# The first network's layer down by seven block products in superchunks two and three, from combined split weights kept in device memory

**Profiler page.** The page is one execution under the profiler, slowest core; times in us unless marked ns, Lnnn a source line. Parts: engine busy times, 40 slices in busy tenths (PEclk is TensorE's granted clock), DMA queues, the critical chain, the costliest instruction groups (busy, mean ns, idle before and its releaser), DMA issues.

```text
span 1016.9 us, 18062 instructions
## 1 busy us (share of the span) xinstructions
PE 992.6 (98%) x6084; PEld 911.7 (90%) x6084; DVE 757.7 (75%) x1533; ACT 543.4 (53%) x1161; POOL 575.5 (57%) x560
## 2 busy tenths in 40 slices
PE   5999999999999999999999999999999999999998
PEld 4777777779999999999999999999889988899887
DVE  6788988878788768787676767687757977478543
ACT  5677777765543555544544445554445544455432
POOL 6977988956885039780168840498006960079200
PEclk9999999999999999999999999999999999999999
DMA  8344444312122212122212221222214122131122
GB/s 274 93 141 135 139 140 142 95 34 83 63 67 80 63 63 82 64 73 65 71 63 71 77 73 52 75 72 75 71 42 145 64 82 66 65 125 57 52 63 93
DMA packets 48267, 87.75 MB, mean 86 GB/s; under 512 B 5074, under 2 KB 14290, under 8 KB 48178
## 3 DMA queue, kind: packets, MB, share of 16 engines
q1 hardware_dynamic: 48178, 86.60, 27.2%
HBM read 77.28 MB, written 4.87 MB: 81 GB/s over the span
## 4 chain that ended last, share of the span: by engine, by line
PE 91%; DVE 5%; issue 2%; ACT 2%; DMA 1%; SPq 0%; POOL 0%; DVEq 0%
PE BK L1100 26%; PE BK L1102 26%; PE BK L1101 26%; PE OP L1069 5%; PE TP L1053 5%; PE SC L1038 3%; DVE PR L785 2%; PE SC L1039 1%; ACT PR L540 1%; DVE X L818 1%; DMA Qraw<-in_qT 1%; DVE PT L807 0%; ACT PR L560 0%; PE BK L1156 0%; DVE NM L785 0%
## 5 line engine op out<-in xcount | busy, mean ns | idle before, releaser
L1100 PE MATMUL BK<-XC,WU 128*128 128x384 f32 x840 | 281.8, 335 | 0.1
L1102 PE MATMUL BK<-XC,WU 128*128 128x384 f32 x840 | 280.7, 334 | 0.0
L1101 PE MATMUL BK<-XC,WU 128*128 128x384 f32 x840 | 280.7, 334 | 0.0
L405 POOL TENSOR_TENSOR ST<-ST 128x256 f32<-128x256 f32 x60 | 61.7, 1028 | 298.3 <-DMA ST<-in_w_up 298.0
L884 DVE TENSOR_TENSOR WU<-ST,WU 128x512 fp32r<-128x512 f32 x177 | 178.4, 1013 | 0.0
L1100 PEld LDWEIGHTS BK<-XC,WU 128*128 128x128 f32 x840 | 157.7, 188 | 1.3 <-issue 0.6
L1101 PEld LDWEIGHTS BK<-XC,WU 128*128 128x128 f32 x840 | 157.7, 188 | 0.3
L1102 PEld LDWEIGHTS BK<-XC,WU 128*128 128x128 f32 x840 | 157.7, 188 | 0.0
L681 ACT ACTIVATE WD<-WR 128x512 fp32r<-128x512 f32 x84 | 53.0, 631 | 169.0 <-PE BK L1102 169.0
L932 DVE TENSOR_TENSOR WD<-WR,WD 128x512 fp32r<-128x512 f32 x84 | 63.0, 750 | 104.4 <-ACT WD L681 104.4
L625 ACT ACTIVATE WU<-ST 128x512 fp32r<-128x512 f32 x177 | 116.8, 695 | 1.0 <-POOL ST L408 1.0
(11 more groups left out here) (112 smaller groups left out, 1948.7 us busy)
## 6 DMA issues: line engine op xcount, KB each, us to landing
ST<-in_w_up SPq DMA_DIRECT2D x120, 256.0 KB, 2.8
WR<-in_w_down SPq DMA_DIRECT2D x84, 256.0 KB, 2.6
Kraw<-in_kT SPq DMA_DIRECT2D x15, 576.0 KB, 4.2
Qraw<-in_qT SPq DMA_DIRECT2D x15, 576.0 KB, 6.1
out_rows<-HF SPq DMA_DIRECT2D x18, 256.0 KB, 2.1
QO<-QA SPq DMA_DIRECT2D x15, 288.0 KB, 6.3
Vt<-in_v SPq DMA_DIRECT2D x16, 256.0 KB, 2.9
Kraw<-in_kT SPq DMA_DIRECT2D x2, 288.0 KB, 3.5
```

Source lines behind the costliest of these rows:

```text
L405: pool.tensor_tensor(raw[:, 3], raw[:, 6], raw[:, 5], ALU.add).then_inc(s_done, 1)
L1100: pe.matmul(dst, w(0), x(0), start=start, stop=False, skip_group_check=skip_group_check)
L1101: pe.matmul(dst, w(0), x(1), start=False, stop=False, skip_group_check=skip_group_check)
L1102: return pe.matmul(dst, w(1), x(0), start=False, stop=stop, skip_group_check=skip_group_check)
```

**Old kernel.**

| what | value |
|---|---|
| time, median of 3 (lowest to highest) | 1016.14 us (1014.98 to 1017.49) |
| the profiled execution: its time, its span | 1018.68 us, 1016.9 us |
| granted TensorE clock | 0.999 of full speed |
| busy share: PE, DVE, ACT, POOL | 98%, 75%, 53%, 57% |
| share of PE in the chain that ended last | 91% |
| matmuls of the first network's layer down, all superchunks | 864, from 316.4 to 642.1 us |
| DMA traffic | 87.75 MB, mean 86 GB/s |

**Computes.**

```python
def _moe_ref(x, w_gate, w_val, w_out, rms_g):      # first network, hidden width 1536
    rms = np.sqrt(np.mean(x * x, axis=-1, keepdims=True) + 1e-06)
    xn = x / rms * rms_g
    g = xn @ w_gate
    silu = g * (1.0 / (1.0 + np.exp(-g)))
    val = xn @ w_val
    return (silu * val @ w_out)

def _moe2_ref(x, w_in, w_out):                     # second network, hidden width 2048
    h = x @ w_in
    g = h - np.tanh(h)
    return (g @ w_out)
```

**Patch.** In superchunks two and three the first network's layer down pairs hidden block m with m + 6 and the first chunk of tokens with the second, and computes the two by two block product with seven products. Each product is three steps of two hidden blocks, 12 matmuls of 384 columns to a step, 21 steps in all. Four sums of hidden blocks (three pieces each) are made in place by GpSimd, partly in units 4, 6 and 8, partly during the layer down; the four sums of `x` blocks for the next superchunk move from VectorE to GpSimd there. VectorE combines the results out of PSUM in ten additions, ScalarE copies four banks.

The seven combinations of weight blocks, split, are made once, during the layer down of superchunk one, which itself stays plain: six more staged units go through the same load, GpSimd sums, ScalarE high part and low part (here the third part on GpSimd), and are stored to device memory. In superchunks two and three each step loads its 512 KB of split weights from there into one of seven slots, which lie in the buffers of the layer up's weights, and ScalarE and VectorE split only the hidden blocks, three steps ahead. The second network and the attention are as before. Lines that only renumber semaphore counts are left out.

```diff
 MS_UNIT = 5
+PAIRS_K = M1 // 2
+DOWN = [(1, 0, 0, 0, True, None), (3, 0, 1, 2, True, 0), (2, 1, 0, 0, False, None), (0, 0, 1, 1, True, 1),
+        (4, 0, 0, 3, True, 2), (6, 1, 1, 2, False, None), (5, 1, 0, 3, False, 3)]
+TWO = PAIRS_K // 2
+STEPS_D = len(DOWN) * TWO
+H_SLOTS, W_SLOTS = 3, 7
+COMBINED = (1, 2)
+STAGED_AT = {0: 0, 1: 1, 3: 2, 5: 3, 7: 4, 8: 5, 10: 6}
+FIRST_XC_AT = {2: (0,), 4: (1, 2), 6: (3,), 9: (4, 5), 10: (6,)}
+STEP_XC_AT = {2: 0, 4: 1, 5: 2, 7: 3, 11: 4, 13: 5, 17: 6}
+STEP_WU_AT = 17
+HALF_SUM_AT = {4: 0, 6: 1, 8: 2}
...
         cum_dram = nc.dram_tensor("cum_scratch", (B * H, 2, S), F32, kind="Internal").ap()
+        pair_dram = nc.dram_tensor("pair_scratch", (7, TWO, P, 2, 2, 2 * P), F32, kind="Internal").ap()
...
+        HS = HW[:, 0:4 * SCW].rearrange("p (s c f) -> p s c f", s=2, c=2)
+        WD = HW[:, 4 * SCW:].rearrange("p (s c f) -> p s c f", s=2, c=2)
         WR = sb("WR", [P, 2, DM], F32)
-        WD = sb("WD", [P, 2, 2, DM], F32R)
...
         ROWS = HF[:, 8:12].rearrange("p a f -> p (a f)").rearrange("p (r f) -> p r f", f=DM)
+        H_SLOT = [HW[:, n * 2 * SCW:(n + 1) * 2 * SCW].rearrange("p (c k f) -> p c k f", c=2, k=2)
+                  for n in range(H_SLOTS)]
+        W_SLOT = ([WU0[:, :, 2 * n:2 * n + 2].rearrange("p c k f -> p c (k f)") for n in range(3)] + [WG[:]]
+                  + [WU1[:, :, 2 * n:2 * n + 2].rearrange("p c k f -> p c (k f)") for n in range(3)])
+        def half_h(i, half, kk):
+            m = i * PAIRS_K + 2 * kk
+            return HF[:, m:m + 2, half * CH:(half + 1) * CH]
...
+                if w == 2:
+                    sp.wait_ge(wu0_lo, 3)
+                elif w > 2:
+                    sp.wait_ge(wu_lo, lo_count(w - 2, 2))
+                    if is_pair(w - 2):
+                        sp.wait_ge(pair_lo, w - 2 - M1 + 1)
+                if is_pair(w):
+                    for k, at in ((w - M1, slice(1, 7, 5)), (w - M1 + PAIRS_K, slice(2, 6, 3))):
...
+            def store_pair(k, part):
+                w = M1 + k
+                if part == 0:
+                    sp.wait_ge(wu_hi, 3 * w)
+                else:
+                    sp.wait_ge(wu_lo, lo_count(w, 2))
+                    sp.wait_ge(pair_lo, k + 1)
+                sp.dma_start(pair_dram[:, k // 2, :, part, k % 2].rearrange("j p f -> p j f"),
+                             WU[w % 2][:, part].bitcast(F32)).then_inc(pair_out[w % 2], 16)
+            def load_step(x, n):
+                g = step(x, n)
+                if n == 0:
+                    for j in range(2):
+                        sp.wait_ge(pair_out[j], 2 * 16 * (PAIRS_K // 2))
+                if g >= W_SLOTS:
+                    sp.wait_ge(step_mm, g - W_SLOTS + 1)
+                if n < W_SLOTS and n != 3:
+                    sp.wait_ge(p_done, 7 * (unit(0, x, M1) - (1 if n < 3 else 0)))
+                q, kk = divmod(n, TWO)
+                sp.dma_start(W_SLOT[g % W_SLOTS].bitcast(F32), pair_dram[DOWN[q][0], kk].rearrange("p c k f -> p c (k f)")
...
-                for k in range(2, DEPTH[mlp]):
-                    load_deep(mlp, sc, k)
+                        load_unit(staged(u) + 2)
+                if x in COMBINED:
+                    for n in range(STEPS_D):
+                        load_step(x, n)
+                elif x == 0:
+                    load_deep(0, 0, 2)
+                    load_deep(0, 0, 3)
+                    load_deep(0, 0, 4)
+                    store_pair(0, 0)
+                    load_deep(0, 0, 5)
+                    store_pair(0, 1)
+                    load_unit(M1 + 2)
+                    store_pair(1, 0)
+                    load_deep(0, 0, 6)
+                    store_pair(1, 1)
+                    load_unit(M1 + 3)
+                    load_deep(0, 0, 7)
...
+            def pair_split(k):
+                w = M1 + k
+                pool.wait_ge(wu_hi, 3 * w)
+                pool.tensor_tensor(WU[w % 2][:, 1, PARTS[2]], ST[:, w % 2, PARTS[2]],
+                                   WU[w % 2][:, 0, PARTS[2]].bitcast(F32), ALU.subtract).then_inc(pair_lo, 1)
+            def sum_h(x, n, kk):
+                first, other, dst, after = (((0, 1), (0, 0), (0, 1), None), ((1, 1), (0, 1), (0, 1), 1),
+                                            ((0, 1), (0, 0), (0, 0), 0), ((1, 0), (0, 1), (1, 0), 2))[n]
+                if n < 2:
+                    pool.wait_ge(h_done, gated(unit(0, x, n * PAIRS_K + 2 * kk + 1) + 1))
+                if n > 0:
+                    pool.wait_ge(h_sum, half_sum(x, min(n - 1, 1), kk))
+                    pool.wait_ge(step_lo, step(x, after * TWO + kk) + 1)
+                    pool.nop(nofuse=True)
+                pool.tensor_tensor(half_h(*dst, kk), half_h(*first, kk), half_h(*other, kk), ALU.subtract
+                                   ).then_inc(h_sum, 1)
+            def sum_x(x, n):
+                dst, a, b = sum_of_x(x % NSC, n)
+                pool.wait_ge(xc_lo, 7 * (x - 1) + XC_SUM_AFTER[n] + 1)
+                pool.wait_ge(xc_sum, 4 * (x - 1) + n)
+                pool.tensor_tensor(dst, a, b, ALU.subtract).then_inc(xc_sum, 1)
             for x, (mlp, sc) in enumerate(PHASES):
                 for i in range(UNITS[mlp]):
                     u = unit(mlp, sc, i)
                     if u + 2 < UP_ALL:
-                        sums(u + 2)
+                        sums(staged(u) + 2)
                     gates(mlp, sc, i)
+                    if x in COMBINED and i in HALF_SUM_AT:
+                        sum_h(x, 0, HALF_SUM_AT[i])
+                if x == 0:
+                    pair_split(0)
+                    pair_split(1)
+                    sums(M1 + 2)
+                    sums(M1 + 3)
+                    pair_split(2)
+                    sums(M1 + 4)
+                    pair_split(3)
+                    sums(M1 + 5)
+                    pair_split(4)
+                    pair_split(5)
+                    sums(M1 + 6)
+                    sums(M1 + 7)
+                elif x in COMBINED:
+                    for kk in range(TWO):
+                        sum_h(x, 1, kk)
+                    sum_x(x + 1, 0)
+                    for kk in range(TWO):
+                        sum_h(x, 2, kk)
+                    sum_x(x + 1, 1)
+                    sum_h(x, 3, 0)
+                    sum_x(x + 1, 2)
...
                 cols = PARTS[part]
-                act.wait_ge(s_done, 4 * u + part + 2)
-                if u >= 2:
-                    act.wait_ge(p_done, 7 * (u - 1))
-                else:
+                act.wait_ge(s_done, 4 * w + part + 2)
+                after = [x for x in COMBINED for i in range(2) if w == staged(unit(0, x, M1) + i)]
+                if w < 2:
                     act.wait_ge(k_lo, 2 * (B * PAIRS - 1))
                     act.wait_ge(q_lo, 2 * (B * PAIRS - 1))
                     act.nop(nofuse=True)
-                act.activation(WU[u % 2][:, 0, cols], ST[:, u % 2, cols], ACT.Copy).then_inc(wu_hi, 1)
+                elif is_pair(w - 2):
+                    act.wait_ge(pair_out[w % 2], 2 * 16 * ((w - 2 - M1) // 2 + 1))
+                elif after:
+                    act.wait_ge(step_mm, step(after[0], STEPS_D if w % 2 else STEPS_D - 4))
+                else:
+                    act.wait_ge(p_done, 7 * (w - 1 if w < M1 + PAIRS_K else w - PAIRS_K - 1))
+                act.activation(WU[w % 2][:, 0, cols], ST[:, w % 2, cols], ACT.Copy).then_inc(wu_hi, 1)
...
+            def split_hi(x, n):
+                g = step(x, n)
+                q, kk = divmod(n, TWO)
+                _, i, half, _, _, summed = DOWN[q]
+                act.wait_ge(y_mm, outs(1, 0))
+                if g >= H_SLOTS:
+                    act.wait_ge(step_mm, g - H_SLOTS + 1)
+                if summed is None:
+                    act.wait_ge(h_done, gated(unit(0, x, i * PAIRS_K + 2 * kk + 1) + 1))
+                else:
+                    act.wait_ge(h_sum, half_sum(x, summed, kk))
+                act.activation(H_SLOT[g % H_SLOTS][:, 0], half_h(i, half, kk), ACT.Copy).then_inc(step_hi, 1)
+            def first_product(x, t):
+                act.wait_ge(step_mm, step(x, TWO))
+                act.wait_ge(h_done, gated(unit(0, x, M1)))
+                act.activation(U[:, t], BK[:, 4 * t, 0:CH], ACT.Copy).then_inc(first_out, 1)
+            def c11(x, t):
+                act.wait_ge(step_mm, step(x, 3 * TWO))
+                act.activation(X[:, t, x * SCW:x * SCW + CH], BK[:, 4 * t, 0:CH], ACT.Copy).then_inc(c11_out, 1)
...
+                if x in COMBINED:
+                    for n in range(STEPS_D):
+                        if n + H_SLOTS < STEPS_D:
+                            split_hi(x, n + H_SLOTS)
+                        if n in (TWO - 1, 3 * TWO - 1):
+                            for t in range(2):
+                                (first_product if n < TWO else c11)(x, t)
+                        if n in STEP_XC_AT:
+                            x_hi(x + 1, STEP_XC_AT[n])
```

(159 more changed lines are left out.)

63 lines of the change are left out of this document (40 added, 23 removed).

**Outcome.** The edit cost 2.9% of the run time.

The changed kernel takes 1046.34 us (median of 4 runs, 1044.93 to 1047.03) against 1016.75 us: slower by the factor 1.0294 (95% interval 1.0281 to 1.0307), where 1008.5 us and a gain were forecast. The medians are 29.6 us apart. The profiled executions span 1043.8 and 1016.9 us, 26.9 us apart; the one of the kernel before was 1.9 us above its median.

The account below looks back on a forecast made before the run. TensorE was taken to bound the kernel; 12.4 us saved, less 3 us waiting in the two changed layers down and 2 us in superchunk one, gives 7.4 us gained: likeliest 1008.5 us, range 1003 to 1018.

Parts of the forecast that it names:

- 72 matmuls less are worth 12.4 us: Layers down of superchunks two and three: 252 matmuls instead of 288 each, at 0.172 us, shed 12.4 us of TensorE time.
- contention costs 1.5 us in each changed layer: Layers down of superchunks two and three: VectorE and GpSimd slow each other, so TensorE waits 1.5 us in each.
- 937 against 685 ns: Duration of the same VectorE subtraction before the change, where GpSimd is busy against where it is not.
- 40 us of work and 30 to 35 us of sums: Each changed layer down: VectorE's work at quiet durations, and GpSimd's thirteen full-sized sums, in a chain ScalarE waits on.
- VectorE's extra weight subtractions cost superchunk one 2 us: Layer down of superchunk one: twelve more subtractions of 0.7 to 1.0 us fill VectorE; TensorE waits 2 us.
- the weight loads cost nothing: Changed layers down: split weights return at 512 KB a step, about 250 GB/s, seven slots ahead; no wait, but unproven.
- The slower case: Contention stretches all three layers down by 5 to 8 us each, or weight loads fall behind: 1022 us; slower 0.14.

**Why the prediction was wrong.**

**The cause of the slowdown.** The change puts GpSimd subtractions of two SBUF operands beside VectorE's, and the two engines take turns on such instructions. In the two changed layers down, thirteen GpSimd sums in each stretched VectorE's split of 768 columns from a median of 0.96 us to 2.56 us in superchunk two, VectorE became the engine that TensorE waits for, and the layers took 57.5 and 54.6 us. With these sums cut to 8 columns, and all else kept, they took 43.9 and 43.9 us and the kernel 1023.3 instead of 1046.3 us: 23 us of the loss. With GpSimd's staging arithmetic in superchunk one (the sums and low parts that prepare the combined weights) cut alone, the kernel took 1036.6 us, 9.7 us less. With the thirteen sums and all of the staging arithmetic cut, it took 1011.8 us, below the 1016.1 us of the kernel before. A part of the loss is clock after the gaps: TensorE's granted clock was 0.97 and 0.91 in the two layers, and 1.00 with the sums cut. How large that part is was not separated.

**That 72 matmuls less are worth 12.4 us: right.** With the sums cut, both layers ran without a gap at 43.9 us, against 49.9 before, 12.0 us together. Here the mechanism and the size were right.

**That contention costs 1.5 us in each changed layer: the step that failed.** It cost 13.6 and 10.7 us (57.5 and 54.6 against 43.9). I took 937 against 685 ns, a mean over instructions of 684 to 1495 ns some of which waited for GpSimd and some not, as a slowdown of a third. Read one by one, an instruction either runs at its own speed or first waits for what is left of the other engine's instruction: up to 2.59 us for a split that alone takes 0.95. The right sum adds the two queues. A GpSimd sum took 1.7 us from the end of the VectorE instruction that it waited for, thirteen of them 22 us; VectorE's own busy time, measured with the sums cut, was 35.87 us. Together that is 58 us (an estimate); measured were 55.88 us of VectorE's busy time in a layer of 57.5. In superchunk three the same sum gives 30.04 and 22, 52 us, less than the 54.6 measured: the sums were not spread over the layer. Most ran within 24.1 us, where VectorE was busy for 23.14 and TensorE issued 91 matmuls of 140, while VectorE had idle time elsewhere. The forecast had 40 us of work and 30 to 35 us of sums, 70 us or more end to end against 43.3 us of TensorE's time, and laid them side by side.

**That VectorE's extra weight subtractions cost superchunk one 2 us: wrong in size and in engine.** The layer down there grew by 13.3 us, from 49.9 to 63.2. With those subtractions cut to 8 of 256 columns it still took 62.1 us; with GpSimd's part cut instead, 50.9. GpSimd's sums for a pair of weight blocks come after the pair's load, ScalarE waits for the sums (up to 5.8 us at once, while GpSimd waited for the load), and ScalarE's and VectorE's splits for the layer itself stand behind in program order. How much of the 12.3 us is this hold-up and how much the turns of GpSimd and VectorE was not separated, and stays open: moving one low part ahead of the next sums shortened the layer by 3 us, moving a load as well by less than 1 us more, and neither moved the kernel's time beyond its scatter.

**What the forecast did not consider: the layer up after superchunk one.** It grew by 3.9 us, and by 6.5 us when the thirteen sums and the staging arithmetic were both cut. There TensorE waited 3.7 us at once for ScalarE's copy of an output bank, which stood in program order behind the next unit's weights, and these had come late.

**That the weight loads cost nothing: right within 1 us.** They moved 177 GB/s over the layer, with up to 418 in short stretches; TensorE's matmuls waited for one once, for 0.7 us. With each load cut to a quarter the kernel took 1047.6 us. The Trainium skill's page "SBUF — State Buffer", in "SBUF: two separate sides", has transfers and engines on ports of their own; that run agrees, with splits about as slow at 42 GB/s (mean 1.80 us) as at 177 (1.86 us).

**The slower case was named, with too small a price and chance.** Contention of VectorE and GpSimd that stretches three layers by 5 to 8 us each was put at 1022 us, and any slowdown at a chance of 0.14. Contention is what decided, but the three layers lost 13.3, 13.6 and 10.7 us.

**The test that turns are the cause, not too much work.** With the thirteen sums, whole, moved from GpSimd to VectorE, VectorE did 55 instructions in 46.23 us instead of 42 in 55.88, the layers fell to 48.7 and 47.6 us and the kernel to 1031.6 us. More work on the fuller engine made it faster, so too much work of VectorE's own is not the cause. That GpSimd's sums are merely slow, and hold up ScalarE as links of a chain, would fit this run too. It does not fit the changed kernel's trace, where VectorE stood still for nothing while the sums ran (busy for 40.40 of 40.4 us in superchunk two), and where every split beside which a GpSimd instruction ended, ended 0.81 to 0.82 us later.

**What to carry to other kernels.**

Work given to GpSimd is not free for VectorE: where both have two operands in SBUF, add their times in one queue, over the stretch in which GpSimd's work really runs, and compare that queue with TensorE's time in the same stretch. On VectorE alone a sum took 0.95 us, where one on GpSimd took 2.5 us, its wait for a turn included. When the slowing of an instruction is estimated from a trace, look at its shortest, median and longest duration and at what ran beside it, not at the mean of a stretch. When preparatory work is threaded into in-order queues, follow one item through load, GpSimd, ScalarE and VectorE, and see what of the main work stands behind it at each.

**What the hardware showed that was not expected.**

- VectorE and GpSimd took whole turns. The same split took 0.94 us at the shortest and 2.60 us at the longest, and in superchunk two's layer down every split beside which a GpSimd instruction ended, ended itself 0.81 to 0.82 us later. VectorE's additions out of PSUM stayed at 0.49 to 0.56 us beside GpSimd's work in the layer up of superchunk two, and ScalarE's copies of 768 columns at 0.83 to 0.85 us beside the sums.
- VectorE's busy time fell by 9.65 us when thirteen instructions were added to it: time spent waiting for a turn is recorded as busy. A high busy share is then no proof of much work.
- After a gap of about 5 us TensorE's granted clock fell to 0.57 for the next 5 us. The Trainium skill's page "TensorE: Matmul & The Clock Gate", in "Part 1: The HAM clock gate", has an idle array fall back to half its clock; the trace agrees, with 0.57.
